# The opening's q, k and v transfers, dealt by pair of heads to two DMA queues

**Trace summary.** The page is one execution under the profiler, slowest core; times in us unless marked ns, Lnnn a source line. Parts: engine busy times, 40 slices in busy tenths (PEclk is TensorE's granted clock), DMA queues, the critical chain, the costliest instruction groups (busy, mean ns, idle before and its releaser), DMA issues.

```text
span 856.9 us, 10865 instructions
## 1 busy us (share of the span) xinstructions
PE 843.2 (98%) x4322; PEld 703.5 (82%) x4322; DVE 579.3 (68%) x993; ACT 375.9 (44%) x620; POOL 18.7 (2%) x29
## 2 busy tenths in 40 slices
PE   6899999999999999999999999999999999999998
PEld 4688888888888889988888888898888888888886
DVE  4698756553455545533448987798988788878775
ACT  3655433333332324333445644565555444545442
POOL 2200000000000000000000000000000000000000
PEclk7999999999999999999999999999999999999999
DMA  9921111111110101002222000100000010001001
GB/s 230 336 67 40 41 41 41 41 41 34 34 35 10 38 3 23 13 4 91 91 92 95 21 1 0 50 1 1 26 1 0 1 50 1 0 1 50 1 0 50
DMA packets 62482, 36.35 MB, mean 42 GB/s; under 512 B 49376, under 2 KB 52704, under 8 KB 62432
## 3 DMA queue, kind: packets, MB, share of 16 engines
q1 hardware_dynamic: 60928, 34.02, 14.2%
q10 hardware_dynamic: 1504, 1.64, 0.7%
HBM read 30.93 MB, written 4.72 MB: 42 GB/s over the span
## 4 chain that ended last, share of the span: by engine, by line
PE 97%; DMA 1%; DVE 1%; SPq 0%; ACT 0%; issue 0%; DVEq 0%
PE banks L900 46%; PE banks L918 23%; PE banks L937 23%; PE banks L881 2%; PE banks L860 1%; DMA k_raw<-in_k_dram 1%; PE banks L871 1%; PE banks L840 0%; PE banks L846 0%; SPq L277 0%; PE banks L946 0%; DVE xy L579 0%; ACT xy L425 0%; DVE qsum L633 0%; DVE xy L687 0%; DVE kneg L575 0%
## 5 line engine op out<-in xcount | busy, mean ns | idle before, releaser
L900 PE MATMUL banks<-xhi,win_hi 128*128 128x512 f32 (+1 forms) x640 | 240.4, 376 | 0.0
L900 PE MATMUL banks<-xhi,win_lo 128*128 128x512 f32 (+1 forms) x640 | 235.6, 368 | 0.0
L900 PE MATMUL banks<-xlo,win_hi 128*128 128x512 f32 (+1 forms) x640 | 235.5, 368 | 0.0
L937 PE MATMUL banks<-wout_hi,g 128*128 128x512 f32 x576 | 189.9, 389 | 0.0
L918 PE MATMUL banks<-g,wout_hi 128*128 128x512 f32 (+1 forms) x640 | 183.2, 371 | 0.0
L900 PEld LDWEIGHTS banks<-xhi,win_hi 128*128 128x128 f32 x640 | 120.6, 188 | 22.4 <-issue 1.0
L900 PEld LDWEIGHTS banks<-xlo,win_hi 128*128 128x128 f32 x640 | 120.6, 188 | 22.1 <-issue 1.0
L900 PEld LDWEIGHTS banks<-xhi,win_lo 128*128 128x128 f32 x640 | 120.6, 188 | 20.3
L918 PEld LDWEIGHTS banks<-g,wout_hi 128*128 128x128 f32 x640 | 115.1, 189 | 20.0
L670 DVE SCALAR_TENSOR_TENSOR g_raw<-g_raw,s_col 128x512 f32<-128x512 f32 (+1 forms) x80 | 55.7, 696 | 110.0 <-ACT g_raw L465 109.8
L937 PEld LDWEIGHTS banks<-wout_hi,g 128*128 128x128 f32 x576 | 108.2, 188 | 22.1
(11 more groups left out here) (77 smaller groups left out, 744.8 us busy)
## 6 DMA issues: line engine op xcount, KB each, us to landing
win_raw<-in_moe_w_in_dram SPq DMA_DIRECT2D x7, 1024.0 KB, 6.3
wout_raw<-in_moe_w_out_dram SPq DMA_DIRECT2D x7, 1024.0 KB, 5.8
out_dram<-xy SPq DMA_DIRECT2D x18, 256.0 KB, 2.6
kbuf<-in_k_dram SPq DMA_DIRECT2D x24, 144.0 KB, 3.3
g_flat<-in_v_dram SPq DMA_DIRECT2D x24, 144.0 KB, 3.5
k_raw<-in_k_dram SPq DMA_DIRECT2D x8, 144.0 KB, 7.6
q_raw<-in_q_dram ACTq DMA_DIRECT2D x4, 256.0 KB, 5.3
win_raw<-in_moe_w_in_dram SPq DMA_DIRECT2D x2, 512.0 KB, 6.6
```

What stands on the lines that cost most here:

```text
L900: last = nc.tensor.matmul(Hb[c % ring][:, 0:w], a[:, i, cols], m, start=(i == 0 and n == 0), stop=(i == KC - 1 and n == XPASS - 1))
L937: last = nc.tensor.matmul(Y[i][:, :], g[:, slot(c), a, rows], m[:, f, :], start=(f == 0 and n == 0), stop=(f == FC - 1 and n == XPASS - 1))
```

**Timings so far.**

| | before |
|---|---|
| median of 3 runs | 857.2 us (856.88 to 860.83) |
| the profiled execution's own time | 858.65 us |
| its span | 856.9 us |
| TensorE matmul busy | 843.2 us (98%) |
| VectorE busy | 579.3 us (68%) |
| ScalarE busy | 375.9 us (44%) |
| mean granted TensorE clock | 0.994 |
| chain of waits, share of TensorE | 97% |
| chain of waits, share of the k transfers of the opening | 1% |
| k_raw transfers (8 of 144 KB), issue to landing | 7.6 us |
| q_raw transfers (4 of 256 KB), issue to landing | 5.3 us |

**Computes.**

```python
q_s = softmax(q, over the 64 columns); k_s = softmax(k, over the 576 rows)
kv  = einsum('bhsd,bhse->bhde', k_s, v)
x   = einsum('bhsd,bhde->bhse', q_s, kv)      # then laid out as 2304 x 512
h   = x @ w_in1;  g = s * relu(h)**2 + b;  x = g @ w_out1
h   = x @ w_in2;  g = h * tanh(softplus(h));  out = g @ w_out2
```

**Patch.** Before, SyncE issued all of the opening's k and then v of pairs 2 and 3, and ScalarE issued all of q and then v of pairs 0 and 1. Now SyncE issues q, k and v of pairs 0 and 2, and ScalarE those of pairs 1 and 3. Pair 1 has k ahead of q, the others q ahead of k, and v comes after q and k of both pairs. The pieces themselves (a k piece is one head, 144 KB; q is 256 KB and v 288 KB for a pair) and the order of work on all engines stay.

```diff
@@ SyncE, the head of its program
-            for p in range(NP):
-                load_k0(sp, Unit(0, p))
-            for p in range(2, NP):
-                load_v0(sp, Unit(0, p))
+            load_q0(sp, Unit(0, 0))
+            load_k0(sp, Unit(0, 0))
+            load_q0(sp, Unit(0, 2))
+            load_k0(sp, Unit(0, 2))
+            load_v0(sp, Unit(0, 0))
+            load_v0(sp, Unit(0, 2))
@@ ScalarE, the head of its program
-            for p in range(NP):
-                load_q0(act, Unit(0, p))
-            for p in range(2):
-                load_v0(act, Unit(0, p))
+            load_k0(act, Unit(0, 1))
+            load_q0(act, Unit(0, 1))
+            load_q0(act, Unit(0, 3))
+            load_k0(act, Unit(0, 3))
+            load_v0(act, Unit(0, 1))
+            load_v0(act, Unit(0, 3))
             act.preload_act_table_set("natural_log_exp_and_others")
```

**Forecast.** TensorE was taken to bound the kernel, through the start of its up-product stream. Pair 0's copy 3.3 us earlier plus a few tenths from the clock summed to 3.6 us off: 853.6 us, range 850.9 to 857.0.

**After the run.** Change in run time: -0.23%.

| | before | after |
|---|---|---|
| median | 857.86 us (856.88 to 860.83, 20 runs) | 856.15 us (854.85 to 859.11, 20 runs) |
| span of the profiled execution | 856.9 us | 854.9 us |
| start of the long stream of up-products in the chain of waits | 33.13 us | 30.93 us |

The ratio of after to before is 0.9977, 95% interval 0.9969 to 0.9986: the kernel is about 2.0 us faster by the ratio, 1.7 us by the two medians. The forecast was 3.6 us less (853.6 us). The direction and the range held; the size was about half of what was forecast.

What follows compares the result with a forecast made beforehand.

Steps and rivals of the forecast that it cites:

- TensorE's stream of up-products: In the chain of waits: starts at 33.13 us, no later piece waits for a transfer; the change is worth what it takes off.
- v, now later in its queue: In the opening's transfers: v lands by 13 to 17 us, near its use.
- The step that failed: Opening: pair 2's k lands at 11.2 us, plus 3.4 us of TensorE work; pair 0's copy at 14.6, 3.3 us earlier.
- a second place in the prediction: In the opening's transfers: q and k of pairs 0 and 1, 1.1 MB, land by about 7 us at 214 to 272 GB/s.
- a few tenths from the clock: TensorE in the opening: idle for less, it keeps its full clock, and a few tenths of a us more come off.
- What could have turned it round: ScalarE in the opening: issuing k stalls it, first exponentials move from 5.5 to beyond 12 us, time about 859 us.

**Why the prediction was right in direction and too large.**

What was right: TensorE's stream of up-products starts when the opening's attention is through, and it never waits for a transfer after that, so the change is worth what it takes off that start. The stream started at 33.13 us before and at 30.93 after, and the rest of the span was 823.8 and 824.0 us. The gain is all made in the first 31 us. v, now later in its queue, was expected near its use, and pair 0's key-value product waited for no transfer.

**The main cause of the 2.0 us.** TensorE transposes k of pairs 0, 1 and 2 and only then returns pair 0, that is, transposes its exponential back, so that VectorE can copy it to SBUF. Before, the second half of pair 1's k landed at 12.57 us, with pair 1's and pair 2's transposes still to do: the copy of pair 0 started at 17.93. After, pair 2's k is the last to land, at 12.24 us, hardly earlier, but only pair 2's transposes stand behind it: the copy started at 15.73 us. That is 2.2 us, 0.33 from the landing and 1.87 from the pair that had its transposes done while the transfer was still under way. That pair 2's k is what the end hangs on after the change was shown by putting 288 KB of v ahead of it: it landed 3.30 us later, and the stream started 3.30 us later. Two other orders gave as much as the change: all v put behind k, with k left on one queue (0.9972 of the time before, 0.9958 to 0.9986), and pair 1's k alone moved to the head of the other queue (0.9969, 0.9957 to 0.9981). So neither two queues for k nor the whole deal is needed; pair 1's k had to come out from under the transfers that shared the DMA engines with it.

**The step that failed.** The prediction took all of q and k, 2.2 MB, as the bytes to move before pair 2's k is in, at the 214 to 272 GB/s of the kernel before, put that landing at 11.2 us and added 3.4 us of TensorE's work up to the copy: 14.6 us. The 3.4 us held (3.49). The landing was mis-sized by 1.0 us: it came at 12.24. The rate wasn't the fault, since 252 GB/s were moved from 2.8 to 12.24 us. The bytes were: 2.57 MB had been moved by the landing, so that at least 0.3 MB of v and weights went in among q and k. With v and the weights held back until pair 2's k was in, 2.23 MB had been moved at its landing, at 11.57 us. Of the 0.67 us between the two, one part, ScalarE's v taken away alone, measured 0.43. Both are near the scatter: pair 0's transposes, with the same pieces ahead of them, started at 7.73, 7.92, 8.06, 8.17 and 8.96 us in five kernels. So how the 1.0 us splits isn't settled.

The same miss has a second place in the prediction, and there it counts as much. Pairs 0 and 1 (1.1 MB) were put at 7 us, and pair 0's transposes started at 8.06, when 1.58 MB had been moved: the pieces behind went in with them. Where TensorE waited for no later k, pair 2's transposes started 3.76 us after pair 0's (8.17 to 11.93 us with v held back, 8.30 to 12.06 with all v behind k). So with pair 0's k as late as it was, pair 2's k at 11.2 us would not have brought the copy to 14.6 but, by an estimate from these traces (8.06 + 3.76 + 3.39), to 15.2, half a microsecond before the 15.73 measured. The prediction hung the copy on pair 2's landing alone.

**What a total of bytes hides.** In the dealt kernels, where both queues carry q and k, pair 2's k lands by what stands ahead of it in its own queue far more than by the total. 288 KB of v put ahead of it cost 3.3 us, of which 0.9 was there already at pair 0's k; 256 KB of q taken from ahead of it, by a swap, brought it 2.1 us earlier (12.24 to 10.1); 576 KB taken off the tail of the other queue gave 0.4. From pair 0's transposes to the landing of pair 2's k, its queue moved 0.56 MB in 4.18 us with the change, 0.85 MB in 6.58 us with v ahead and 0.29 MB in 2.18 us with the swap: 133, 129 and 135 GB/s, somewhat over half of the 236 GB/s that both moved together from 8 to 12.6 us with the change. The Trainium skill, in "DMA: Bandwidth & Descriptors", section "Queues, rings and completion order", has each DMA engine take turns between the queues that have work for it, packet by packet. These three runs agree with that.

The share isn't the same for every mix. In the kernel before, pair 1's k (0.29 MB) took 4.73 us behind pair 0's on a queue that carried k alone, 62 GB/s, with v in the other queue; with that v taken away, it was in some 2.4 us earlier or more. With pair 1's k alone moved to the other queue, pair 2's k came in 2.6 us after pair 0's (112 GB/s), but pair 3's, with v beside it, took 5.2 us (57 GB/s).

**A second term that failed: a few tenths from the clock.** The sum had 0.3 us for TensorE keeping its full clock. The recorded clock was indeed 1.00 from 8 to 12.6 us instead of 0.50, but the six transposes of a pair took 1.17 to 1.22 us both before and after, and from pair 2's transposes to the copy it was 3.39 and 3.45 us. Nothing came of it: 3.3 + 0.3 forecast, 2.2 + 0 measured at the start of the stream. Such a gain can be had, though: with all v behind k, where TensorE waited for pair 0's k alone, its work sped up before the copy, pair 0's return took 0.67 us instead of 1.29, and that copy came 2.55 us after pair 2's transposes. The Trainium skill, in "TensorE: Matmul & The Clock Gate", section "Seeing it yourself", warns that the recorded clock events have been seen to be unreliable; the durations here are a case of it.

**What could have turned it round and didn't.** ScalarE's issues were feared to stall its exponentials to beyond 12 us. They ended at 6.6 us, its first exponential moved from 5.5 to 7.9 us, and the next, of k, waited 1.5 us for VectorE anyway. With two of its issues gone its table load came 1.5 us earlier, and the stream moved only with the landing of k.

**What to carry to other kernels.**

Ask of a late transfer how much work of the engine stands behind its landing, and not only when it lands: here a landing 0.33 us earlier was worth 2.2 us, since one pair's transposes had been done ahead of it. Look also for the next bound: once pair 2's k was in time, pair 0's k, the first that TensorE works on, set the copy. To say when a piece lands, count the bytes ahead of it in its own queue at that queue's share of the rate, and take the share from a trace with the same mix beside it: it was 129 to 135 GB/s where both queues carried q and k, and 57 to 62 for k alone beside v. The total over both queues is too coarse. And try the smallest reorder first: what is needed last (v) behind what is needed first (k) gave as much as dealing everything over two queues.

**What the runs showed of the hardware that was not expected.**

The recorded clock and the speed of the work came apart. In the kernel after, a pair's six transposes took 1.19 us at a recorded clock of 1.00, just as in the kernel before, where they ran at 0.50; with pair 2's k ahead of its q, pair 0's six took 0.69 us at 1.00. So between two traces the recorded clock didn't tell how fast the transposes ran; their duration does.

A low clock in the opening is dear: with pair 2's k ahead of its q, the profiled execution was granted 0.61 to 0.70 of full clock from 18 to 33 us and needed 19.6 us instead of 15.2 for the same work, 4.4 us more, which is twice the gain of the change.

With k and q mixed on a queue from the start, the six kernels that did so moved 208 to 228 GB/s from 2.8 to 5 us; the two with k on one queue and q at the head of the other moved 271 (the kernel before) and 294 GB/s. It evened out: from the start to 8 us the kernel before had moved 1.63 MB and the kernel after 1.58. Why the first microseconds differ wasn't tried.
